# Joining the two 16-row halves of the first triangular inverse on TensorE, with the loads around it reordered

### What does this kernel compute?

```python
k_n = k / (norm(k) + 1e-6)                    # per token, B, H, S, D = 4, 8, 768, 48
for t in range(S):
    y[t] = q[t] @ state                       # state: 48 x 48 for each head
    state += beta[t] * outer(k_n[t], v[t] - state.T @ k_n[t])
x = y as (3072, 384)
m = ((x @ w_a) * (x @ w_b)) @ w_out           # 384 -> 1536 -> 384
h = m @ w_in                                  # 384 -> 2048
out = (max(h, 0) + alpha * min(h, 0)) @ w_out2
```

### What was edited?

For the first pair, row steps 19 to 34 and the copy `low16` are gone. With the 16x16 blocks ready, VectorE transposes the upper-left one (UP), TensorE multiplies it with the lower-left corner of the matrix (J1, 64 small products for a chunk), ScalarE copies the result out, TensorE multiplies by the other block (J2, 64 more), and VectorE subtracts that from `xt`; the full transpose is done in two halves before. J1 and J2 of chunk 0 stand ahead of H2, those of chunk 1 beside H2 and H4 of chunk 0. `corner` lies in `g_sb`, which GpSimd blanks, and ScalarE fills (CR). GG(2,1) and GG(3,1) move from ahead of the join to beside H3 of chunk 0 and of chunk 1, with banks of their own; the 8x8 copy moves ahead of the copy GC on ScalarE. Of the loads of k and q by features the second half of the rows is issued by ScalarE. On the sync queue v of chunk 1, and so k by rows of the second pair and the first nine weights behind it, wait for `up_ok`. The fillers F are fewer and elsewhere.

```diff
-        spare = bank[0], bank[2]
+        gg_bank = {(3, 0): (bank[0], bank[2]), (2, 1): (bank[1], bank[4]), (3, 1): (bank[4], bank[5])}
+        gg_turn = {(3, 0): 0, (2, 1): 1, (3, 1): 2}
+        j_bank = bank[0], bank[2]
...
+        corner = g_sb[:, 0:2].rearrange("p a (u i) -> p (a u) i", i=SB)
+        turned = g_sb[:, 2:4].rearrange("p a (u i) -> p (a u) i", i=SB)
+        upright = prod[:].rearrange("p b x -> p (b x)")[:, 0:SB * BB].rearrange("p (u c) -> p u c", c=BB)
...
-        seq += [("F", 3)] * 9 + [("SQ", 0), ("KS", 0), ("SQ", 1), ("KS", 1), ("KN", 0), ("KI", 0)]
+        seq += [("F", 3)] * 13 + [("SQ", 0), ("KS", 0), ("SQ", 1), ("KS", 1), ("LTA", 0), ("KN", 0), ("LTA", 1), ("KI", 0)]
         seq += [("GK", 0), ("GE", 0, 0), ("GE", 0, 1), ("DG0", 0), ("GK", 1), ("GE", 1, 0), ("GE", 1, 1), ("DG0", 1), ("IN", 0)]
-        seq += [("GQ", 0), ("GQ", 1), ("GC",), ("LOW", 0, EB), ("GG", 2, 0), ("LOW", 0, BB), ("GG", 3, 0), ("GG", 2, 1), ("GG", 3, 1)]
-        for n in range(4, 15):
-            seq += [("F", 3, R16 + n)] * 2
-        for n in range(1, ROWS + 1):
-            seq += [("ROW", 0, n)]
-        seq += [("XT", 0)] + [("F", 3, ROWS)] * 3
+        seq += [("CR",), ("GQ", 0), ("GQ", 1), ("LOW", 0, EB), ("GC",), ("GG", 2, 0), ("GG", 3, 0)]
+        for n in range(1, R16 + 1):
+            seq += [("ROW", 0, n)] + [("F", 3, n)] * (2 * (n > R8))
+        seq += [("UP",), ("J1", 0), ("F", 3, R16), ("F", 3, R16), ("XT", 0), ("J2", 0), ("F", 3, R16), ("F", 3, R16)]
 
         seq += [("PT", 0, 0, 0), ("PT", 0, 1, 0)]
-        beside0 = {(0, "H2"): [("PT", 0, 1, 1), ("SQ", 2)], (0, "H3"): [("KS", 2)], (0, "HY"): [("XL", 0, 0, T)],
+        beside0 = {(0, "H2"): [("PT", 0, 1, 1), ("J1", 1), ("SQ", 2)], (0, "H3"): [("GG", 2, 1), ("KS", 2)],
+                   (0, "H4"): [("J2", 1)], (0, "HY"): [("XL", 0, 0, T)],
                    (1, "H1"): [("PT", 1, 0, 0), ("WS", 0)], (1, "H2"): [("PT", 1, 1, 0), ("WS", 1), ("SQ", 3)],
-                   (1, "H3"): [("PT", 1, 1, 1), ("WS", 2)], (1, "H4"): [("KS", 3), ("KN", 1), ("WS", 3), ("WT", 0), ("WT", 1)]}
+                   (1, "H3"): [("GG", 3, 1), ("PT", 1, 1, 1), ("WS", 2)], (1, "H4"): [("KS", 3), ("KN", 1), ("WS", 3), ("WT", 0), ("WT", 1)]}
         for c, kinds in enumerate((("H2", "H3", "H4", "HS", "HY"), ("H1", "H2", "H3", "H4", "HY", "HS"))):
             for kind in kinds:
-                seq += [(kind, c)] + [("F", 0, 1)] * (3 * (kind not in ("HS", "HY"))) + beside0.get((c, kind), [])
+                some = 0 if kind in ("HS", "HY") else 1 if (c, kind) in ((0, "H2"), (0, "H3"), (0, "H4"), (1, "H3")) else 3
+                seq += [(kind, c)] + beside0.get((c, kind), []) + [("F", 0 if c else 3, R16)] * some
...
-        def load_kq(queue, p, e):
-            queue.dma_start(kqz(p)[LOW[0], e, 0:4], kq[p, e, 0].rearrange("d s (w t) -> d s w t", t=T)).then_inc(kq_ld[p % 2], 16)
-            queue.dma_start(kqz(p)[LOW[1], e, 0:3], kq[p, e, 1, :, 0:3].rearrange("d s (w t) -> d s w t", t=T)).then_inc(kq_ld[p % 2], 16)
-            queue.dma_start(kqz(p)[LOW[1], e, 4], kq[p, e, 1, :, 3].rearrange("d (w t) -> d w t", t=T)).then_inc(kq_ld[p % 2], 16)
+        def load_kq(queue, p, e, h):
+            if h == 0:
+                queue.dma_start(kqz(p)[LOW[0], e, 0:4], kq[p, e, 0].rearrange("d s (w t) -> d s w t", t=T)).then_inc(kq_ld[p % 2], 16)
+            else:
+                queue.dma_start(kqz(p)[LOW[1], e, 0:3], kq[p, e, 1, :, 0:3].rearrange("d s (w t) -> d s w t", t=T)
+                                ).then_inc(kq_ld[p % 2], 16)
+                queue.dma_start(kqz(p)[LOW[1], e, 4], kq[p, e, 1, :, 3].rearrange("d (w t) -> d w t", t=T)).then_inc(kq_ld[p % 2], 16)
+
+        def load_kq0(queue, i, e, h):
+            two = slice(1, 4 + h, 2 + h) if i else slice(0, 3, 2)
+            queue.dma_start(kq0[LOW[h], e, two], kq[0, e, h, :, i:i + 3:2].rearrange("d s (w t) -> d s w t", t=T)
+                            ).then_inc((qt0_ld if i else kt0_ld)[e], 16)
...
-                    if c == 2:
+                    if c == 1:
+                        sp.wait_ge(up_ok, 1)
+                    elif c == 2:
...
+                    if (c, g) in gg_bank:
+                        if (c, g) == (2, 1):
+                            pe.wait_ge(pt0_ok, 3)
+                        elif (c, g) == (3, 1):
+                            pe.wait_ge(sp_free, 4)
+                            pe.wait_ge(pt0_ok, 4)
+                        bk, filled = gg_bank[c, g], (sp_full, sp_full)
...
+                elif kind == "J1":
+                    c = st[1]
+                    if c == 0:
+                        pe.wait_ge(sp_free, 2)
+                        pe.wait_ge(corner_ok, 1)
+                        pe.wait_ge(up_ok, 1)
+                    for n in range(c * U, c * U + U):
+                        for i in range(4):
+                            mm = pe.matmul(j_bank[0][quad(i), n * BB:n * BB + BB], corner[quad(i), n, :], upright[quad(i), n, :],
+                                           start=True, stop=True)
+                    mm.then_inc(j1_full, 1)
+                elif kind == "J2":
+                    c = st[1]
+                    pe.wait_ge(j1_ok, c + 1)
+                    if c == 0:
+                        pe.wait_ge(xh16_ok, 1)
+                    for n in range(c * U, c * U + U):
+                        for i in range(4):
+                            mm = pe.matmul(j_bank[1][quad(i), n * BB:n * BB + BB], turned[quad(i), n, :], xt[quad(i), n, BB:SB],
+                                           start=True, stop=True)
+                    mm.then_inc(j2_full, 1)
...
+                        if c < 2:
+                            pe.wait_ge(join_ok, c + 1)
...
+            load_kq0(act, 0, 0, 1)
+            load_kq0(act, 0, 1, 1)
...
+                elif kind == "LTA":
+                    if st[1] == 0:
+                        act.wait_ge(vinit, 4)
+                        for e in range(2):
+                            load_kq0(act, 1, e, 1)
+                    else:
+                        act.wait_ge(padded, 1)
+                        for e in range(2):
+                            load_kq(act, 1, e, 1)
+                elif kind == "CR":
+
+                    act.wait_ge(dg_ok, 2)
+                    act.wait_ge(dgp_ok, 1)
+                    act.wait_ge(dgv_ok, 1)
+                    act.wait_ge(blank, 2)
+                    act.activation(corner[:, :, BB:SB], dgc[:, :, BB:SB], ACT.Copy, scale=low_rows[:, 0:1]).then_inc(corner_ok, 1)
+                elif kind == "J1":
+                    c = st[1]
+                    act.wait_ge(j1_full, c + 1)
+                    act.copy(turned[:, c * U:c * U + U, 0:BB],
+                             j_bank[0][:, c * U * BB:c * U * BB + U * BB].rearrange("p (u c) -> p u c", c=BB)).then_inc(j1_ok, 1)
...
+                elif kind == "UP":
+
+                    dve.wait_ge(solve, R16 + 1)
+                    dve.transpose(upright.rearrange("p u c -> p c u"), inv[:, 0:BB].rearrange("p c r -> p c r")).then_inc(up_ok, 1)
+                elif kind == "XT" and st[1] == 0:
+                    for rows in (slice(BB, SB), slice(0, BB)):
+                        ins = dve.transpose(xt[:, :, rows].rearrange("p n r -> p r n"), inv[:, :, rows].rearrange("p c r -> p r c"))
+                        if rows.start:
+                            ins.then_inc(xh16_ok, 1)
+                    ins.then_inc(solve, NSOL - R16 - 1)
+                elif kind == "J2":
+
+                    c = st[1]
+                    dve.wait_ge(j2_full, c + 1)
+                    corr = j_bank[1][:, c * U * BB:c * U * BB + U * BB].rearrange("p (u r) -> p u r", r=BB)
+                    dve.wait_ge(xh16_ok, 1)
+                    dve.tensor_tensor(xt[:, c * U:c * U + U, BB:SB], xt[:, c * U:c * U + U, BB:SB], corr, ALU.subtract
+                                      ).then_inc(join_ok, 1)
...
+            for i in range(4):
+                ins = pool.tensor_copy(low_rows[quad(i)], upper[quad(i), 1, BB + SB * (1 - i % 2):BB + SB * (1 - i % 2) + 1])
+            ins.then_inc(blank, 1)
+            pool.wait_ge(blank, 1)
+            pool.memset(g_sb[:], 0.0).then_inc(blank, 1)
+            pool.wait_ge(blank, 2)
...
-                        pool.wait_ge(solve, ROWS + 1)
+                        pool.wait_ge(solve, R16 + 1)
+                    elif c == 1:
+                        pool.wait_ge(join_ok, 1)
```

More of the change, by code:

```diff
@@ L120, in build @@
         xt = sb("xt", [P, SB, SB])
+        low_rows = sb("low_rows", [P, 1])
+        corner = g_sb[:, 0:2].rearrange("p a (u i) -> p (a u) i", i=SB)
+        turned = g_sb[:, 2:4].rearrange("p a (u i) -> p (a u) i", i=SB)
+        upright = prod[:].rearrange("p b x -> p (b x)")[:, 0:SB * BB].rearrange("p (u c) -> p u c", c=BB)
         r_sb = sb("r_sb", [P, 2, UH, D])
@@ L145, in build @@
         gk_full, gk_free, gq_full, pt0_ok = sem("gk_full"), sem("gk_free"), sem("gq_full"), sem("pt0_ok")
```

(29 more changed lines are left out.)

### What does the profiler show before the change?

How to read it: one execution, slowest core, us unless ns; L and a number is a source line. 1 busy time by engine, 2 the same in 40 slices (tenths; PEclk the granted TensorE clock), 3 DMA queues, 4 the chain that set the end, 5 groups by cost and what they waited for, 6 DMA issues and landing times.

```text
span 1009.2 us, 23146 instructions
## 1 busy us (share of the span) xinstructions
PE 986.9 (98%) x9823; PEld 828.3 (82%) x9823; DVE 557.7 (55%) x883; ACT 374.1 (37%) x698; POOL 111.3 (11%) x109
## 2 busy tenths in 40 slices
PE   5899999999999999999999999999999999999998
PEld 4468878897888898888888788889788888888898
DVE  7869764565765444676344495445477443322433
ACT  3345345552324342324343322434132433312433
POOL 4125554450000010000001000001000000000000
PEclk9999999999999999999999999999999999999999
DMA  9248889788965566875557786457666456766662
GB/s 219 77 147 284 287 277 286 246 289 261 268 188 158 168 204 202 233 228 173 160 161 234 210 249 182 153 160 219 192 185 188 142 158 196 225 191 193 192 191 80
DMA packets 88117, 203.34 MB, mean 201 GB/s; under 512 B 11568, under 2 KB 31152, under 8 KB 87536
## 3 DMA queue, kind: packets, MB, share of 16 engines
q1 hardware_dynamic: 87584, 201.56, 65.9%
q10 hardware_dynamic: 432, 0.30, 0.1%
HBM read 166.04 MB, written 31.46 MB: 196 GB/s over the span
## 4 chain that ended last, share of the span: by engine, by line
PE 95%; DVE 3%; issue 1%; DMA 1%; ACT 0%; SPq 0%; POOL 0%; DVEq 0%; POOLq 0%
PE bank L477 29%; PE bank L478 28%; PE bank L479 28%; PE bank L535 2%; PE bank L639 1%; PE bank L560 1%; PE bank L585 1%; PE bank L604 1%; PE bank L591 1%; PE bank L588 1%; PE bank L633 1%; PE bank L636 1%; DMA kq<-in_kq_dram 1%; PE bank L516 0%; PE bank L505 0%
## 5 line engine op out<-in xcount | busy, mean ns | idle before, releaser
L882 ACT CAST g_hi<-g_sb 128x512 fp32r<-128x512 f32 x168 | 104.2, 620 | 243.0 <-DVE g_sb L1161 152.8
L477 PE MATMUL bank<-x_hi,w_two 128*128 128x512 f32 x432 | 169.8, 393 | 0.0
L478 PE MATMUL bank<-x_lo,w_two 128*128 128x512 f32 x432 | 168.5, 390 | 0.0
L479 PE MATMUL bank<-x_hi,w_two 128*128 128x512 f32 x432 | 168.2, 389 | 0.0
L1166 DVE SCALAR_TENSOR_TENSOR g_sb<-f_sb,neg_alpha,e_sb 128x512 f32<-128x512 f32 x96 | 75.7, 789 | 165.4 <-ACT f_sb L877 165.3
L1172 DVE TENSOR_TENSOR g_lo<-g_sb,g_hi 128x512 fp32r<-128x512 f32 x168 | 121.2, 721 | 68.2 <-ACT g_hi L882 67.9
L477 PE MATMUL bank<-w_two,g_hi 128*128 128x384 f32 x384 | 130.8, 341 | 0.0
L479 PE MATMUL bank<-w_two,g_lo 128*128 128x384 f32 x384 | 128.8, 335 | 0.0
L478 PE MATMUL bank<-w_two,g_hi 128*128 128x384 f32 x384 | 128.6, 335 | 0.0
L1161 DVE TENSOR_TENSOR g_sb<-e_sb,bank 128x512 f32<-128x512 f32 x72 | 49.4, 686 | 137.3 <-PE bank L479 137.0
L477 PE MATMUL bank<-m_hi,w_two 128*128 128x512 f32 x288 | 115.8, 402 | 0.0
(11 more groups left out here) (126 smaller groups left out, 1360.2 us busy)
## 6 DMA issues: line engine op xcount, KB each, us to landing
w_two<-split_scratch SPq DMA_DIRECT2D x340, 384.0 KB, 3.5
split_scratch<-w_two SPq DMA_DIRECT2D x68, 384.0 KB, 4.5
v_raw<-in_v_dram SPq DMA_DIRECT2D x12, 384.0 KB, 4.3
out_dram<-o_sb SPq DMA_DIRECT2D x23, 192.0 KB, 3.7
kq<-in_kq_dram SPq DMA_DIRECT2D x10, 384.0 KB, 5.8
k_raw<-in_kr_dram SPq DMA_DIRECT2D x5, 768.0 KB, 6.7
w_ring<-in_win_dram SPq DMA_DIRECT2D x16, 192.0 KB, 4.3
w_ring<-in_wout_dram SPq DMA_DIRECT2D x16, 192.0 KB, 4.4
```

What stands on the lines that cost most here:

```text
L477: pe.matmul(dst, lhs_hi, rhs_hi, start=start, stop=False)
L478: pe.matmul(dst, lhs_hi, rhs_lo, start=False, stop=False)
L479: return pe.matmul(dst, lhs_lo, rhs_hi, start=False, stop=stop)
L882: act.copy(g_hi[:, j % GR], g_sb[:, j % GR]).then_inc(gh_ok, 1)
```

### How long did it take before?

| what | value |
|---|---|
| time, median of 3 | 1012.21 us (1012.08 to 1012.84) |
| profiled execution, its own time | 1011.05 us |
| its span | 1009.2 us |
| PE busy | 986.9 us (98%) |
| DVE busy | 557.7 us (55%) |
| ACT busy | 374.1 us (37%) |
| POOL busy | 111.3 us (11%) |
| chain that ended last, PE | 95% |
| chain that ended last, DVE | 3% |

### What happened to the run time?

The kernel now needs 0.95% more time.

The changed kernel takes 1021.82 us (median of 4 runs, 1019.48 to 1024.71) against 1012.15 us for the kernel before on the same chip: a ratio of 1.0095, with a 95% interval of 1.0069 to 1.0122. It is slower by 9.7 us, where 7.7 us less were forecast.

A forecast was written before the change was run, and what follows sets the result against it. The prediction took the dependent chain up to the first feed-forward product as the bound. H2 10.7 us earlier, less 3.0 us given back inside the chunks, netted 7.7 us: 1004.5 us, range 1001.8 to 1007.8 us.

The forecast's parts named there:

- What bounds the kernel: Up to the first feed-forward product at 67.72 us: one dependent chain, TensorE full behind it, so losses there reach the end.
- What the join saves: Ahead of H2 of chunk 0: 16x16 blocks at about 25.5 us, 6.1 us of new steps, H2 10.7 us earlier.
- J1 and J2 as 1.9 us each of busy time and nothing else: In the new join: 128 matmul records each, priced at H3's 0.90 us per 62, so 1.9 us each.
- The stretch behind H2, taken as 3.0 us longer: Inside the two chunks: J1 of chunk 1, two Gram steps and J2 exceed their gaps by 0.8, 1.0, 0.9, 0.3 us.
- The held-back loads "cost nothing": Loads waiting on the sync queue: over 15 us remain until they are read, so no cost.
- k and q of the second pair "should land earlier": Loads ahead of the second pair's Gram steps: less in the queues beside them, so earlier than the 23.63 us of before.
- the way named for the time to end on the other side: Second pair's k and q land some 8 us late and the chain waits: 1014.5 us; slower by over 0.2% had chance 0.02.
- the milder forms of late loads and slower products alone: Upper bound of the range: 1 or 2 us of wait, or J1 and J2 at 1.50 us per 64.

### Why was the prediction wrong?

The main cause: the change slowed the kernel because the join's 256 small products on TensorE (J1 and J2 of both chunks) come as 512 pairs of weight load and matmul (two for each product), and TensorE runs through them faster than its instructions arrive. With five or six long matmuls in the place of each group of 64 (the join's values left out), and all else of the change kept, the ratio to the kernel before fell from 1.0095 to 0.9981. The second cause is the new order of the loads: with the loads as before the ratio was 1.0034. With both undone it was 0.9945, 1006.26 us, inside the range that was forecast.

Taken in this order the shares are -0.55% for the rest of the change, +0.89% for the small products and +0.61% for the loads, which is +0.95%, or 9.6 us; they add up because each is the difference of two of the ratios. In the other order the loads cost 0.36% and the products 1.14%. Of the 0.61% for the loads, 0.47% is ScalarE's issuing of half of the k and q loads; the 0.14% for holding the other loads until UP is within the intervals.

- **What bounds the kernel.** The prediction said that whatever the dependent chain ahead of the first feed-forward product loses or gains, the end does too. Right: that product came 11.57 us later and the span was 11.4 us longer.
- **What the join saves.** Predicted: the 16x16 blocks at 25.5 us, since the 8x8 copy no longer waits, and H2 of chunk 0 at 31.6 us. With the loads as before the blocks were ready at 25.45 us; with long matmuls in place of the small products as well, H2 (the first step of a chunk that multiplies with the joined inverse) started at 31.61 us. That the second number fits is luck. J1 and J2 were over-sized, some 1.25 us of busy time each instead of 1.9 us, while the fillers that the change itself puts ahead of J1, for which the sum had no term, took about as much back: with the loads as before they took 1.93 us.
- **The step that failed: J1 and J2 as 1.9 us each of busy time and nothing else.** It priced products by the time that TensorE is busy with them, and put the supply of their instructions at nothing. The busy time was 1.26 and 1.25 us; the waits around it were the cost. In the changed kernel's view of TensorE's waits (line, releaser, us in total, times, longest), the gaps without a releaser are:

```profile
PE bank L569 <- issue: 4.5, 6, 3.5
PE bank L634 <- issue: 1.9, 2, 1.5
PE bank L588 <- issue: 1.1, 1, 1.1
PE bank L631 <- issue: 1.0, 2, 0.6
PE bank L647 <- issue: 0.9, 1, 0.9
PE bank L578 <- issue: 0.8, 1, 0.8
```

  That is 10.2 us between 20 and 80 us; in the kernel before the same view has no such wait from 26 to 80 us. With the long matmuls and the loads as before the three longest such gaps are 1.4, 1.2 and 0.6 us. In the burst the gaps stand at equal distances: between the 3.54 us gap and the next TensorE did 1 filler, 64 matmul records of H2 and 61 of J1, 126 pairs with their weight loads; between that one and the 0.58 us gap 67 of J1 and 59 of H3, again 126 pairs, some 252 instructions and a few waits. Later ones lie two or three times as far apart, with one or two blocks crossed unseen between them. The instruction queue moved 0.21 MB in 13 packets in the first 80 us, 16 KB each, against 10 packets before and 10 with the long matmuls. The page "Runtime: NRT & Kernel Launch" of the Trainium skill, section "Instruction fetch mechanics", says that instructions come in 16 KiB blocks of 256 over the sequencer's own DMA queue, and that the cost of crossing a block is mostly hidden. The trace agrees with the block; hidden it was not, at up to 3.54 us for one.

  The records of the single packets tie the gaps to the blocks. In the changed kernel the 16 KB packets ended at 39.69, 43.56 and 47.15 us, and TensorE went on from its gaps at 41.23, 44.86 and 48.53 us, 1.54, 1.30 and 1.38 us later. With the loads as before they ended at 29.66, 33.60 and 37.50 us, and it went on at 31.05, 35.01 and 38.92 us, 1.39 to 1.42 us later. The kernel before has the same sign once, while loads fill the DMA engines; a packet there ended at 18.86 us, 1.65 us ahead of this restart:

```profile
20.51 1.54 PE L516 MATMUL bank<-kq 48*64 48x64 f32 x43 [5.80 <-issue]
```

- **The stretch behind H2, taken as 3.0 us longer.** It became 12.1 us longer. The gaps recur in it, and TensorE lost its clock: the granted clock fell at 39.3 us, inside the 3.54 us gap, and from 45 to 60 us it was 0.62 of 2.4 GHz, so largely at 1.2 GHz, against 0.99 before. The last 32 matmul records of HY (a chunk's output step) took 1.88 us instead of 1.03, and 59 of H3 1.49 us instead of 0.90 for 62. With the long matmuls the clock stayed at 2.4 GHz from 30 us on, and the stretch took 29.6 us against the 28.4 us forecast. So the term was about right as a total, though 3.2 us of those 29.6 were three gaps without a releaser. That the clock was lost through the gaps fits where it fell, in the changed kernel and with the loads as before (at 33.5 us, in a gap of 2.72 us); no run shows what the clock does under small products without gaps.
- **The held-back loads "cost nothing".** Wrong for the gap ahead of H2. Released by UP (the first transpose) at 29.7 us, they filled the DMA engines from 32 to 38 us. TensorE ran out of instructions at 37.68 us, and the packet that it needed began only at 38.81 us, as the loads ended. Windows of the changed kernel (start and end, length, PE busy with the count of its matmuls, PEclk, DMA share, GB/s):

```profile
34.00:36.00 2.00, 1.23 (x86) 1.00 1.01 349
36.00:38.00 2.00, 1.25 (x127) 1.00 1.06 385
38.00:40.00 2.00, 0.00 (x0) 0.83 0.53 193
```

  In two kernels with k and q on the sync engine that differ only in this release, the gap ahead of H2 was 5.19 us with the loads beside it and 1.88 us without. What the hold costs in time is less clear: with k and q on the sync engine, 1016.51 us with the hold until UP and 1015.09 us with none, and the intervals overlap. Releasing them as late as H4 was no cure: ScalarE then waited for `k_raw` until 53.87 us in its order ahead of the copies that H4 needs, and the time was 1023.71 us.
- **k and q of the second pair "should land earlier".** Wrong, and that was the way named for the time to end on the other side, at 8 us; it came at less than half that size. Their Gram steps started at 27.16 us instead of 23.63. The issue was late: the last of these loads was issued at 13.69 us and took 13.43 us to land, where with all of them on the sync engine it was issued at 9.76 us and took 13.87 us. ScalarE's timeline shows it waiting for the small load of alpha, and only then issuing its part; the copies for the solver stand behind that and started at 14.18 us instead of 10.98 us, with k by rows for the norms 1.7 us late besides:

```profile
12.36 0.22 ACT L819 ACTIVATE neg_alpha<-alpha_cols 128x16 f32<-128x16 f32 x1 [2.04 <-DMA alpha_cols<-in_alpha_dram]
...
13.69 0.44 ACTq L394 DMA_DIRECT2D kq<-in_kq_dram  x1
14.18 3.32 ACT L846 COPY dgc<-gs 32x256 f32<-32x256 f32 x8 [1.61 <-DVE gs L1143]
```

  With all of these loads on the sync engine the Gram steps started at 23.68 us and the kernel took 1016.51 us.
- **The range** held the milder forms of late loads and slower products alone. It had no term for the supply of instructions, which was the largest, at 9.0 to 11.5 us.

What stays open: the runs replace small products by few long ones, which changes the number of instructions, the rate of use and perhaps the clock together; they do not tell how far the same products, spread out, would be free of gaps. With the loads as before the gap ahead of H2 was 2.72 us, though the DMA engines were idle, against 1.61 and 1.88 us in the runs with the late release. The records tell a part of it: TensorE had already waited 1.07 us in J2, used up the next block in 1.25 us, until 32.29 us, and the packet after it ran from 32.16 to 33.60 us. What sets the start of a packet is not shown.

### What carries over to other kernels?

Count instructions as well as busy time when work moves to TensorE: 64 products of 32x16 look like 1.25 us, but here they used up 256 instructions in that time, and each block has to be fetched. A gap ahead of TensorE with no releaser, which recurs after some 126 pairs of load and matmul or a multiple of that, is the sign of it; replacing the products by a few long matmuls of the same length prices it in one run. A bulk load released into such a burst made the gap longer here, by 3.3 us, and an issue placed on an engine's queue inherits every wait ahead of it there, here the one for alpha.

### What did the runs show of the hardware that was not expected?

- TensorE can outrun its instructions: with the DMA engines idle, gaps of 0.85 to 2.72 us stood after each 252 instructions or so from 30 to 43 us. It went on 1.2 to 1.7 us after the end of a 16 KB packet of its instruction queue.
- That packet can be held up by bulk loads: with them beside it, it began at 38.81 and at 35.44 us, as their traffic ended; with the loads held back until H4, at 31.82 us.
- Small products in four quadrants are quick while instructions last: 128 matmul records of J1 took 1.26 us, 9.8 ns each.
- In the kernel before the granted clock reads 1.00 until its first record, at 35.1 us, whatever the matmuls show. In its windows (start and end, length, PE busy with its matmuls, PEclk, DMA share, GB/s) four fillers of 512 columns fall into one microsecond and seven into another, both at 1.00:

```profile
32.00:33.00 1.00, 1.00 (x4) 1.00 0.00 0
36.00:37.00 1.00, 1.00 (x7) 1.00 0.00 0
```

  The means of 0.998 and 0.978 for the two spans therefore overstate their difference; durations of one kind of matmul tell more.
